# Attention work of a looped unit in two slots of four on the tensor engine, its k side four slots earlier, in other PSUM columns

**Profiler page.** One profiled execution on the slowest core, in us unless ns is written; L12 is line 12 of the kernel. 1 busy time (PEld: TensorE's weight loads), 2 busy tenths in 40 slices (PEclk: granted clock), 3 DMA queues, 4 the chain that ended last, 5 costly groups with the idle time before them and its releaser, 6 DMA issues.

```text
span 1427.4 us, 26831 instructions
## 1 busy us (share of the span) xinstructions
PE 1410.2 (99%) x8124; PEld 1219.2 (85%) x8125; DVE 905.1 (63%) x1761; ACT 766.8 (54%) x1574; POOL 393.3 (28%) x345
## 2 busy tenths in 40 slices
PE   7999999999999999999999999999999999999998
PEld 5888888888888888888888988888888888888886
DVE  8996888886688887578888666676323323342221
ACT  6876576766666575657676666563324223242221
POOL 4422343532253433334343323221000000001001
PEclk9999999999999999999999999999999999999999
DMA  9631022121012122002121002035411411501110
GB/s 243 171 75 65 1 73 47 51 51 49 1 48 51 53 46 51 24 1 73 37 61 26 24 1 82 1 104 173 161 46 41 157 44 33 169 29 52 37 42 34
DMA packets 132383, 90.25 MB, mean 63 GB/s; under 512 B 107160, under 2 KB 113048, under 8 KB 132128
## 3 DMA queue, kind: packets, MB, share of 16 engines
q1 hardware_dynamic: 126128, 69.49, 18.3%
q0 software_dynamic: 5840, 18.92, 3.5%
q10 hardware_dynamic: 288, 0.33, 0.1%
HBM read 69.80 MB, written 21.28 MB: 64 GB/s over the span
## 4 chain that ended last, share of the span: by engine, by line
PE 94%; DVE 2%; POOL 1%; ACT 1%; issue 1%; DMA 0%; SPq 0%; POOLq 0%; DVEq 0%; ACTq 0%
PE ps L586 28%; PE ps L587 28%; PE ps L588 28%; PE ps L806 2%; PE ps L680 2%; PE ps L772 1%; PE ps L702 1%; PE ps L686 1%; PE ps L691 1%; PE ps L722 1%; PE ps L672 0%; PE ps L643 0%; DVE wo_lo L1263 0%; DMA q_sb<-q 0%; DVE gs L1115 0%
## 5 line engine op out<-in xcount | busy, mean ns | idle before, releaser
L1553 POOL TENSOR_TENSOR g_lo<-gs,g_hi 128x384 fp32r<-128x384 f32 x191 | 195.0, 1021 | 564.0 <-ACT g_hi L911 563.9
L586 PE MATMUL ps<-x_hi,wi_hi 128*128 128x384 f32 x768 | 277.9, 362 | 0.0
L587 PE MATMUL ps<-x_lo,wi_hi 128*128 128x384 f32 x768 | 260.1, 339 | 0.0
L588 PE MATMUL ps<-x_hi,wi_lo 128*128 128x384 f32 x768 | 260.0, 339 | 0.0
L899 ACT ACTIVATE usq<-ps 128x384 f32<-128x384 f32 x192 | 94.0, 490 | 283.9 <-PE ps L588 283.2
L587 PE MATMUL ps<-wo_lo,g_hi 128*128 128x512 f32 x570 | 226.8, 398 | 0.0
L586 PE MATMUL ps<-wo_hi,g_hi 128*128 128x512 f32 x570 | 225.6, 396 | 0.0
L588 PE MATMUL ps<-wo_hi,g_lo 128*128 128x512 f32 x570 | 225.1, 395 | 0.0
L1112 DVE SCALAR_TENSOR_TENSOR gs<-gs,ps 128x384 f32<-128x384 f32 x192 | 105.9, 551 | 141.3 <-ACT gs L906 140.1
L1363 DVE TENSOR_TENSOR t_lo<-ps,t_hi 128x512 fp32r<-128x512 f32 x37 | 25.6, 691 | 241.8 <-ACT t_hi L1001 241.8
L1115 DVE TENSOR_TENSOR gs<-gs,usq 128x384 f32<-128x384 f32 x192 | 171.4, 893 | 0.0
(11 more groups left out here) (225 smaller groups left out, 2699.7 us busy)
## 6 DMA issues: line engine op xcount, KB each, us to landing
w_raw<-w SPq DMA_DIRECT2D x10, 2048.0 KB, 10.1
xrow<-scratch SPq DMA_DIRECT2D x36, 257.0 KB, 2.6
v_sb<-v SPq DMA_DIRECT2D x60, 144.0 KB, 3.3
k_sb<-k SPq DMA_DIRECT2D x56, 144.0 KB, 3.2
q_sb<-q SPq DMA_DIRECT2D x56, 144.0 KB, 3.0
in_raw<-w_in SPq DMA_DIRECT2D x8, 512.0 KB, 5.6
out_raw<-w_out SPq DMA_DIRECT2D x8, 512.0 KB, 6.3
scratch<-pad_d SPq DMA_DIRECT2D x8, 257.0 KB, 4.3
```

Source lines behind the costliest of these rows:

```text
L586: mm(out_, a_hi, b_hi, start=first, stop=False)
L587: mm(out_, a_hi, b_lo, start=False, stop=False)
L588: return mm(out_, a_lo, b_hi, start=False, stop=last)
L1553: G.tensor_tensor(g_lo[:, (s - 1) % 3], gs[:, (s - 1) % 2], g_hi[:, (s - 1) % 3].bitcast(F32), ALU.subtract).then_inc(glo_ready, 1)
```

**Starting point.**

| | us |
|---|---|
| median of 3 runs | 1429.99 |
| lowest, highest | 1429.02, 1430.61 |
| span of the profiled execution | 1427.4 |
| tensor engine busy (matmul) in it | 1410.2 (99%) |
| weight loads, overlapping them | 1219.2 (85%) |
| vector, scalar, GpSimd busy | 905.1, 766.8, 393.3 |
| share of the chain of waits on the tensor engine | 94% |

**Task.**

```python
def _attn_ref(q, k, v):                       # (8, 8, 576, 64) each
    q_s = np.exp(q - np.max(q, axis=-1, keepdims=True))
    q_s = q_s / (np.sum(q_s, axis=-1, keepdims=True) + 1e-09)
    k_s = np.exp(k - np.max(k, axis=2, keepdims=True))
    k_s = k_s / (np.sum(k_s, axis=2, keepdims=True) + 1e-09)
    kv = np.einsum('bhsd,bhse->bhde', k_s, v)
    return np.einsum('bhsd,bhde->bhse', q_s, kv)

def _moe_ref(x, w_in, w_out):                 # (4608, 512), (512, 2048), (2048, 512)
    h = x @ w_in
    return (h - np.tanh(h)) @ w_out

def _moe2_ref(x, expert_emb, tau, w1, w2):
    # cosine logits / tau, argmax picks the expert, softmax gives the gate
    for e in range(E):
        h = np.maximum(x[mask] @ w1[e], 0.0)
        out[mask] = gate_w[mask, None] * (h @ w2[e])
```

**Patch.** On the tensor engine a unit's steps stood in four slots of four: the k transposition at -4 and the first output half at 0, the row of maxima at -3 and the second output half at 1, the first half of q at -2, the second half of q and the k-v sums at -1. Now the sums (-4), both output halves (0) and the k transposition (-8) stand in one slot, and the row of maxima (-6) and both halves of q (-2) in another. The steps of the k side on the other engines move with them. The k transposition and the row go to columns 384 and up of bank B, the sums to columns 384 and up of bank A, the second half of q to bank A. The waits are changed to suit, and a unit's k and v are loaded ahead of its q. The start-up is as before.

```diff
--- before.py
+++ after.py
@@ -41,6 +41,7 @@
 NCH = NBLK * FC1
 SUPER = 3 * FC1
 HALF = S // 2
+SIDE = BLK
 HW = HD + 1
 VW = 2 * HW
 
@@ -104,9 +105,9 @@
 FILL = 15
 
 EVENTS = dict(
-    PE=(("kT", -4), ("row", -3), ("qa", -2), ("qb", -1), ("kv", -1), ("outa", 0), ("outb", 1)),
-    ACT=(("qexp", -4), ("row", -2), ("qa", -2), ("qb", -1), ("outa", 0), ("outb", 1)),
-    DVE=(("kT", -4), ("outa", 0), ("outb", 1), ("qsum", -4), ("row", -3), ("qmax", -7), ("kv", -1), ("kfold", -5)),
+    PE=(("kv", -4), ("outa", 0), ("outb", 0), ("kT", -8), ("row", -6), ("qa", -2), ("qb", -2)),
+    ACT=(("outa", 0), ("outb", 0), ("qa", -2), ("qb", -2), ("qexp", -4), ("row", -5)),
+    DVE=(("outa", 0), ("outb", 0), ("kT", -7), ("kv", -3), ("qsum", -4), ("row", -6), ("qmax", -7), ("kfold", -9)),
     POOL=(("qmax", -5), ("qsum", -3)))
 
 C_ONE, C_DOWN, C_BASE, C_EXP, C_BIAS, C_FULL = 0, 1, 9, 17, 26, 27
@@ -416,6 +417,10 @@
             else:
                 part(x, i, i // UPB, i % UPB, i % 2, None)
 
+    def sums(bank, t):
+
+        return bank if t is None else bank[:, SIDE:512]
+
     def earlier(u):
 
         return 1 if u == UPB else u
@@ -453,11 +458,11 @@
 
         def load_unit(u, par):
 
-            sp.wait_ge(qTb_ready, u - 1)
-            load(q_sb[:, par], q_d, q_in, u, par)
             sp.wait_ge(kv_ready, u - 1)
             load(k_sb[:, par], k_d, k_in, u, par)
             load(v_sb[:, par], v_d, v_in, u, par, HW)
+            sp.wait_ge(qTb_ready, u - 1)
+            load(q_sb[:, par], q_d, q_in, u, par)
 
         def load_piece(what, i):
 
@@ -636,7 +641,8 @@
                 q_ = q_normal[:, u]
             if what == "qa":
                 pe.wait_ge(q_normed, u + 1)
-                pe.wait_ge(kmax_done, u + 1)
+                if t is None:
+                    pe.wait_ge(kmax_done, u + 1)
                 if not isinstance(u, int) or u >= UPB:
                     pe.wait_ge(xlo_b, (earlier(u) if t is None else u) + 1)
                 for r in range(3):
@@ -653,31 +659,43 @@
                     last.then_inc(kmaxT_ready, 1)
                     return
                 pe.wait_ge(kfolded, u + 1)
+                pe.wait_ge(k_centred, u)
                 if t == 31:
                     pe.wait_ge(xlo_b, u + 1)
-                else:
-                    pe.wait_ge(qTb_copied, u)
-                nc.tensor.transpose(bankB[:, 0:SP], kfold_[:], ident[0:SP, 0:SP]).then_inc(kmaxT_ready, 1)
+                nc.tensor.transpose(bankB[:, SIDE:SIDE + SP], kfold_[:], ident[0:SP, 0:SP]).then_inc(kmaxT_ready, 1)
             elif what == "row":
 
                 pe.wait_ge(kmax_done, u + 1)
-                if not isinstance(u, int) or u >= UPB:
-                    pe.wait_ge(xlo_a, earlier(u) if t is None else u)
+                if t is not None:
+                    nc.tensor.transpose(bankB[0:SP, SIDE:SIDE + P], kmax_[:, 0:1].broadcast_to([P, SP]),
+                                        ident[:]).then_inc(maxrow_ready, 1)
+                    return
+                if u >= UPB:
+                    pe.wait_ge(xlo_a, earlier(u))
                 for h in range(2 if opens(u) else 1):
                     last = nc.tensor.transpose(bankA[0:SP, h * P:(h + 1) * P], kmax_[:, h:h + 1].broadcast_to([P, SP]), ident[:])
                 last.then_inc(maxrow_ready, 1)
             elif what == "qb":
-                pe.wait_ge(qTa_copied, u + 1)
+                if t is None:
+                    pe.wait_ge(qTa_copied, u + 1)
+                else:
+                    pe.wait_ge(xlo_a, u)
+                    pe.wait_ge(kvb_ready, u + 1)
+                bank = bankB if t is None else bankA
                 for r in range(3):
-                    last = nc.tensor.transpose(bankB[:, SP * r:SP * (r + 1)], q_[:, r + 3], ident[0:SP, 0:SP])
+                    last = nc.tensor.transpose(bank[:, SP * r:SP * (r + 1)], q_[:, r + 3], ident[0:SP, 0:SP])
                 last.then_inc(qTb_ready, 1)
             elif what == "kv":
                 pe.wait_ge(k_exp, u + 1)
                 pe.wait_ge(*arrived(v_in, u, par))
+                if t is not None:
+                    pe.wait_ge(qTb_copied, u)
+                if t == 31:
+                    pe.wait_ge(xlo_a, u)
                 for r in range(R):
                     for h in range(2):
                         k_rh = per_head(k_)[:, h, r] if opens(u) else k_[:, r, h * HD:(h + 1) * HD]
-                        last = mm(bankA[h * HD:(h + 1) * HD, 0:HW], k_rh,
+                        last = mm(sums(bankA, t)[h * HD:(h + 1) * HD, 0:HW], k_rh,
                                   v_[:, r, h * HW:(h + 1) * HW], start=r == 0, stop=r == R - 1)
                 last.then_inc(kv_ready, 1)
             if what in ("outa", "out"):
@@ -686,8 +704,6 @@
                 mm(bankA[:, 0:HALF], kv_, qT_[:, 0:HALF], start=True, stop=True).then_inc(oa_ready, 1)
             if what in ("outb", "out"):
                 pe.wait_ge(qTb_copied, u + 1)
-                if t not in (None, 11):
-                    pe.wait_ge(kmax_done, u + 2)
                 mm(bankB[:, 0:HALF], kv_, qT_[:, HALF:S], start=True, stop=True).then_inc(ob_ready, 1)
 
         def routing(m, s):
@@ -928,7 +944,7 @@
                 nc.scalar.copy(qT_[:, 0:HALF], bankB[:, 0:HALF]).then_inc(qTa_copied, 1)
             elif what == "qb":
                 act.wait_ge(qTb_ready, u + 1)
-                nc.scalar.copy(qT_[:, HALF:S], bankB[:, 0:HALF]).then_inc(qTb_copied, 1)
+                nc.scalar.copy(qT_[:, HALF:S], (bankB if t is None else bankA)[:, 0:HALF]).then_inc(qTb_copied, 1)
             elif what == "row":
                 act.wait_ge(k_centred, u + 1)
                 fn(k_, k_, ACT.Exp).then_inc(k_exp, 1)
@@ -940,6 +956,8 @@
                 nc.scalar.copy(x_hi[:, c, col:col + HALF], bankA[:, 0:HALF]).then_inc(xhi_a, 1)
             if what in ("outb", "out"):
                 act.wait_ge(ob_ready, u + 1)
+                if t not in (None, 7, 11):
+                    act.wait_ge(kmaxT_ready, u + 3)
                 nc.scalar.copy(x_hi[:, c, col + HALF:col + S], bankB[:, 0:HALF]).then_inc(xhi_b, 1)
 
         def route_part(what, j, g):
@@ -1146,10 +1164,12 @@
 
                     V.tensor_reduce(kmax_[:], both_banks(u)[:, :, 0:HALF], axis=AX.X, op=ALU.max).then_inc(kmax_done, 1)
                     return
-                turned = bankB[:, 0:SP] if t is not None else both_banks(u)[:, :, 0:HALF]
+                turned = bankB[:, SIDE:SIDE + SP] if t is not None else both_banks(u)[:, :, 0:HALF]
                 V.tensor_reduce(kmax_[:, 0:1], turned, axis=AX.X if t is not None else AX.XY, op=ALU.max).then_inc(kmax_done, 1)
             elif what == "row":
                 dve.wait_ge(maxrow_ready, u + 1)
+                if t is not None:
+                    dve.wait_ge(qTa_copied, u)
                 if opens(u):
                     folded = bankA[0:SP, 2 * P:3 * P]
                     V.tensor_reduce(folded, bankA[0:SP, 0:2 * P].rearrange("p (h i d) -> p h d i", h=2, i=2),
@@ -1158,11 +1178,12 @@
                     row = folded.rearrange("p (h d) -> p h d", h=2).unsqueeze(2).broadcast_to([SP, 2, R, HD])
                     V.tensor_tensor(per_head(k_), per_head(k_), row, ALU.subtract).then_inc(k_centred, 1)
                     return
-                V.tensor_tensor(k_, k_, bankA[0:SP, 0:P].unsqueeze(1).broadcast_to([SP, R, P]),
+                row = bankA[0:SP, 0:P] if t is None else bankB[0:SP, SIDE:SIDE + P]
+                V.tensor_tensor(k_, k_, row.unsqueeze(1).broadcast_to([SP, R, P]),
                                 ALU.subtract).then_inc(k_centred, 1)
             elif what == "kv":
                 dve.wait_ge(kv_ready, u + 1)
-                V.tensor_scalar_add(krec_[:, 0:1], bankA[:, HD:HD + 1], 1e-9).then_inc(kv_step, 1)
+                V.tensor_scalar_add(krec_[:, 0:1], sums(bankA, t)[:, HD:HD + 1], 1e-9).then_inc(kv_step, 1)
                 dve.wait_ge(kv_step, u * 2 + 1)
                 V.reciprocal(krec_[:, 1:2], krec_[:, 0:1]).then_inc(kv_step, 1)
                 if t is None:
@@ -1170,7 +1191,7 @@
                 dve.wait_ge(kv_step, u * 2 + 2)
                 for h in range(2):
                     a = slice(h * HD, (h + 1) * HD)
-                    last = V.tensor_scalar(kv_[a, a], bankA[a, 0:HD], krec_[a, 1:2], None, ALU.mult)
+                    last = V.tensor_scalar(kv_[a, a], sums(bankA, t)[a, 0:HD], krec_[a, 1:2], None, ALU.mult)
                 last.then_inc(kvb_ready, 1)
             if what in ("outa", "out"):
                 dve.wait_ge(xhi_a, u + 1)
```

**Outcome.** Run time stayed within half a per cent, up by 0.17%.

The kernel after took 1432.43 us (median of 20 runs, 1431.41 to 1433.83), the kernel before 1429.93 us beside it (20 runs): ratio 1.0017, 95% interval 1.0010 to 1.0024. It is slower by 2.5 us, within 1.4 to 3.4 us, which is 0.17% of the time.

A forecast was written before the change was run, and what follows sets the result against it. The prediction took the tensor engine to bound the loop; dropping 48 visits at 0.035 us saves 1.7 us, about 1.1 us after routing slots, with no new wait expected, giving 1428.9 us, range 1426.5 to 1432.0.

The forecast's parts named there:

- the tensor engine sets the pace of the loop: Loop, 600 to 800 us: tensor engine busy all 200.00 us, vector 165.60, scalar 130.29.
- the saving: Tensor engine in the loop: two of four visits dropped for each of 24 units, 48 x 0.035 = 1.7 us saved.
- one price, read from transpositions: Single-transposition slot in the loop: 4.34 - 4.23 (dense work) - 0.075 (transposition) = about 0.035 us per visit beyond its work.
- Where routing products stand in an emptied slot that slot is still entered, which leaves about 1.1 us: Loop slots emptied of attention work but holding routing: still entered, cutting the 1.7 us saving to about 1.1 us.
- The rival: Loop: bunched copies delay activation work, tensor engine waits some 0.25 us per unit, 1435 us; slower by over 0.2% had 0.15.
- The slack: Loop: a slot's slack was expected to absorb the output halves, exponential and q sums bunched on scalar and vector.

**Why the prediction was wrong.**

It said 1428.9 us, from 1426.5 to 1432.0, most likely a change within 0.2% and rather faster than slower; measured was 1432.4 us, slower by 2.5 us. That is 0.17%, within the 0.2%, but above the range and the other way.

The main cause is in the loop, 1.3 of the 2.5 us, read slot by slot: the merged attention work saved nothing (four slots of a unit 19.65 us before, 19.66 after), and the routing products, which before had entered in company of attention work, cost more where the change left them alone (ranks 0.34 in place of 0.21 us).

- That the tensor engine sets the pace of the loop was right: it stays full, and moving the loads alone on the kernel before changed nothing (1430.17 against 1430.26 us).
- The step that failed is the saving: "48 x 0.035 = 1.7 us", two visits fewer for each of 24 units, each at 0.035 us beyond its work. It took one price, read from transpositions, for every visit, whatever stands beside it. The price holds for half of q: with one half put back into a slot of its own, the two slots concerned took 9.12 us in place of 9.08. But joining the row with the first half of q saved nothing (8.83 against 8.82 us), joining the two output halves 0.01 us (9.42 against 9.43), and joining the sums and the k transposition with the outputs cost 0.05 us more (10.58 against 10.53). So the term was about zero and not 1.7 us.
- One such border can be seen: right behind the k-v sums the first output half takes 0.59 us to the second, apart from them 0.49 us. With the sums moved to the end of their visit it was 0.49 us again, but the slot without routing fell only from 6.36 to 6.34 us, since the transposition now ahead of the sums took 0.18 in place of 0.03 us; the loop was 0.7 us shorter, mostly in slots with routing. The weights of the first output half start to load together with its matmul behind the sums, and 0.23 us ahead of it with the sums last; why was not tested.
- "Where routing products stand in an emptied slot that slot is still entered, which leaves about 1.1 us" counted only a saving that is lost there; the routing itself became dearer, so that the total had the wrong sign. Ranks rose from 0.21 us behind the k-v sums to 0.34 us alone, 6 times in the loop (0.77 us); logits from 0.32 to 0.39 us, 6 times (0.45 us); logits behind attention work from 0.36 us (half of q) to 0.47 us (row and both halves), 3 times (0.32 us), there with a wait for vector in it. Small gains elsewhere give back 0.23 us: 1.31 us in all. Moving the routing to other slots was no test of this total, since it made new waits (1442.68 us); this part rests on the periods alone, and why the products cost more alone was not tested.
- The rival, that crowded scalar and vector make the tensor engine wait some 0.25 us for each of 24 units, came to about 0.1 us three times, the wait just named. The slack did absorb the rest.
- Not foreseen at all: 0.8 us behind the last matmul. The change took 18 instructions from the tensor engine's queue, and with that the last 16 KB load of instructions, which had run behind the packets of the last store, overlapped them (it began 3.4 in place of 4.9 us after the last matmul), and the store landed 3.8 us after its issue in place of 3.0. Both ways, in one trace each: with the 18 instructions put back as waits that never wait, the kernel after ended 6.60 us after its last matmul in place of 7.68 and took 1431.17 us, 1.0008 of the kernel before (0.9999 to 1.0018), where the loop's 1.3 us alone give 1.0009; nine instructions added to the kernel before made its end 7.66 us in place of 6.90 and its time 1432.21 us against 1430.41, of which the end explains 0.8 us. The change also added 24 instructions to vector's queue and 6 to scalar's; they stayed where the tensor engine's were put back, so they don't make the end.

The remaining 0.4 us of the difference of medians are open. In both records of the kernel after the tensor engine came to full speed later in the start-up, and these start-ups were 0.5 to 2.0 us longer than two of the kernel before. But the kernel before with nine instructions added had it late as well, and four variants of the kernel after had it early (half of q split off, sums last, routing moved, 18 instructions added). So it isn't shown to belong to the change, and one profile of each can't say how often it comes. The mean granted clock on record for each run was 0.998 or lower in 28 of 30 runs of the kernel after and in 32 of 65 of the kernel before; a longer end lowers it too, and the runs of before at 0.999 or more were only 0.2 us shorter in the median, so it doesn't settle the question.

**What to carry to other kernels.**

Where one engine is full, moving its small work changes only the border costs, and here these went from a gain of 0.035 us to a loss of 0.05 us with the neighbours: price each pair from slots in which it stands, joined and apart, and look also at what stays behind in the emptied places. Compare two traces by the period of like slots, not by busy time, which said 100% for both. When two kernels differ by less than a microsecond or two, split the spans into start-up, body and end first: a few instructions more or fewer in one queue can move the end by as much as the change is worth.

**What the runs showed of the hardware.**

Instruction loads compete with data. In the seven traces in which the last 16 KB load began 3.0 to 3.7 us after the last matmul, and so overlapped the packets of the last store (from 3.6 us on), the end came 7.6 to 8.8 us after that matmul; in the three in which it began at 4.5 us or later it came after 6.6 to 6.9 us. In all seven the store's last packet ended 0.9 to 1.0 us after the load had ended, also where the load took 1.9 us in place of 1.0 to 1.4 and the end came latest (8.8 us); in the three the packets had ended at 4.4 to 4.7 us, as the load began or before. The Trainium skill, "Runtime: NRT & Kernel Launch", section "Instruction fetch mechanics", says that instructions are refilled in blocks of 16 KiB, 256 instructions, by a DMA queue that the sequencer drives itself, and that a taken branch out of the loaded window forces a load. The trace agrees on the size (58 packets, 0.95 MB before), and with 18 instructions fewer there were 57; no run here tests the branch.

The speed of the tensor engine in the start-up. Same instructions, timeline of before and then of after (start, duration):

```profile
20.89 0.42 PE L643 MATMUL ps<-ident,q_normal 96*128 96x96 f32 x3
21.95 0.92 PE L680 MATMUL ps<-v,qkv 96*64 96x65 f32 x24 [0.65 <-ACT qkv L934]
...
23.20 0.68 PE L686 MATMUL ps<-qT,kvb 128*128 128x288 f32 x2
```

```profile
21.30 0.69 PE L649 MATMUL ps<-ident,q_normal 96*128 96x96 f32 x3
22.15 1.57 PE L698 MATMUL ps<-v,qkv 96*64 96x65 f32 x24 [0.16 <-ACT qkv L950]
...
24.18 1.22 PE L704 MATMUL ps<-qT,kvb 128*128 128x288 f32 x2
```

The column of the granted clock shows 1.00 for both here, but the durations are those of 2.4 GHz before and of 1.2 GHz after; the trace's clock record has its first entry at full speed 20.6 us after the first instruction before and 27.3 us after it in the other. In both the engine waited for loads until 11 us. Ahead of the rise it was busy for 3.00 of the 3.60 us from 17.00 to 20.60 us before, and for 6.84 of the 7.00 us from 20.30 to 27.30 us after. Of ten records six had it at 20.6 to 23.4 us and four at 26.7 us or later. The Trainium skill, "TensorE: Matmul & The Clock Gate", section "What's actually happening", says that this point differs from run to run of the same kernel. The one kernel recorded twice shows it alike (27.3 and 26.8 us for the kernel after); two kernels with the same start-up work, half of q split off and the sums last, had it at 23.4 and 21.1 us.
